# A fused attention and two-layer MLP kernel: one projection pass over all 128 rows, a first addition that becomes a copy, and two changes of order

## What was changed

1. `dots`: the fourth pass takes 128 rows of weights and of `km` in place of 64. Rows 64 to 127 of `pw[:, 3]` are zero already; rows 64 to 127 of `km` are set to zero once, by a new POOL memset of 64 x 1536 at the start, which PE, DVE and POOL wait for with the other constants.
2. `add_y`: for the first slice (the three chunks k = 0, 1, 2) DVE copies PSUM to `y_acc` in place of adding; POOL's memset of `y_acc` and its semaphore go.
3. POOL, first pair: `w_out2_low(3)` moves from ahead of the scale of pair 2's q to behind k_lo of head 3.
4. The end of attention: the last unit's `x_of` and the last `x_low` go from POOL to DVE, with a semaphore of their own for ACT, and six of the 24 passes left of w3 by w_out2 move ahead of the last unit's `weighted`.

```diff
-        CONSTANTS = 9
+        CONSTANTS = 10
...
+            pool.wait_ge(rows_set, 9)
+
+            pool.memset(km[HD:P, :, :].bitcast(F32), 0.0).then_inc(rows_set, 1)
             pool.wait_ge(rows_set, CONSTANTS)
...
-                if first:
-                    w_out2_low(3)
                 if 2 * pr + 4 < HEADS:
                     scale_q(pr + 2, 0)
...
                     k_lo(2 * pr + 3, 1)
                     pool.wait_ge(k_lo_done, 2 * pr + 4)
+                    if first:
+                        w_out2_low(3)
                     w3_low(pr)
...
             x_of(2 * HEADS - 2, 2, PAIRS - 1)
             pool.wait_ge(x_done, 2 * HEADS - 1)
-            x_of(2 * HEADS - 1, 3, PAIRS - 1)
-            pool.wait_ge(x_done, 2 * HEADS)
-            x_low(PAIRS - 1)
-            pool.wait_ge(x_lo_done, PAIRS)
...
+            pool.wait_ge(x_lo_done, PAIRS)
             w_low(of_layer(0) + 1, high(w_c, 1), low(w_c, 1), 1)
             pool.wait_ge(w_lo_done, of_layer(0) + 2)
-            pool.memset(y_acc[:, :, :], 0.0).then_inc(y_zero, 1)
-            pool.wait_ge(y_zero, 1)
...
             def x_high(pr):
-                act.wait_ge(x_done, 4 * pr + 4)
+                if pr == PAIRS - 1:
+                    act.wait_ge(x_last_done, 1)
+                act.wait_ge(x_done, min(4 * pr + 4, 2 * HEADS - 1))
...
+            dve.wait_ge(o_sum_done, 2 * HEADS)
+            dve.wait_ge(r_in[1], 16 * PAIRS)
+            last = slice((PAIRS - 1) * SEQ, PAIRS * SEQ)
+            dve.tensor_tensor(x_raw_flat[HD:P, last][:, HALF:].rearrange("d (j p) -> d j p", p=P),
+                              o_sum[HD:P, 1].rearrange("d (j p) -> d j p", p=P),
+                              r_sb[HD:P].rearrange("d (p j) -> d j p", j=TILES)[:, 3:],
+                              ALU.mult).then_inc(x_last_done, 1)
+            dve.wait_ge(x_hi_done, PAIRS)
+            dve.tensor_tensor(x_lo_flat[:, last], x_raw_flat[:, last], x_hi_flat[:, last].bitcast(F32),
+                              ALU.subtract).then_inc(x_lo_done, 1)
...
             def add_y(n, t, first=False):
-                if first:
-                    dve.wait_ge(y_zero, 1)
                 for m in range(KT):
                     dve.wait_ge(y_mm_done, 4 * n + m + 1)
 
+                    at = y_acc[:, m, t * CHUNK:(t + 1) * CHUNK]
+                    if first:
+                        dve.tensor_copy(at, psum[:, 4 + m, :]).then_inc(y_add_done, 1)
+                        continue
...
-                pe.matmul(m_ps, pw[0:HD, 3], km[0:HD, par, at], start=False, stop=True).then_inc(dots_done, 1)
+                pe.matmul(m_ps, pw[:, 3], km[:, par, at], start=False, stop=True).then_inc(dots_done, 1)
...
+            pe.wait_ge(w_lo_done, W3 + FT)
+            last_fused = fused_terms(FT - 1, slice(0, DM))
+            for i, (w, o) in enumerate(last_fused[:6]):
+                pe.matmul(psum[:, 2, :], w, o, start=(i == 0), stop=False)
             for third in range(3):
                 weighted(2 * HEADS - 1, 3, third, HEADS - 1)
+            for i, (w, o) in enumerate(last_fused[6:]):
+                mm = pe.matmul(psum[:, 2, :], w, o, start=False, stop=(i == len(last_fused) - 7))
+            mm.then_inc(wc_mm_done, 1)
...
-            pe.wait_ge(w_lo_done, W3 + FT)
-            product(2, fused_terms(FT - 1, slice(0, DM))).then_inc(wc_mm_done, 1)
```

More of the change, by code:

```diff
@@ L179, in attention_mlp @@
         x_done = sem("x_done")
+        x_last_done = sem("x_last_done")
         x_hi_done = sem("x_hi_done")
@@ L184, in attention_mlp @@
         w_lo_done = sem("w_lo_done")
-        y_zero = sem("y_zero")
         h_done = sem("h_done")
@@ L848, in add_y @@
             def add_y(n, t, first=False):
-                if first:
-                    dve.wait_ge(y_zero, 1)
                 for m in range(KT):
                     dve.wait_ge(y_mm_done, 4 * n + m + 1)
+                    at = y_acc[:, m, t * CHUNK:(t + 1) * CHUNK]
+                    if first:
+                        dve.tensor_copy(at, psum[:, 4 + m, :]).then_inc(y_add_done, 1)
+                        continue
                     after(dve, y_add_done, 4 * (n - NCH) + m + 1)
-                    at = y_acc[:, m, t * CHUNK:(t + 1) * CHUNK]
                     dve.tensor_tensor(at, psum[:, 4 + m, :], at, ALU.add).then_inc(y_add_done, 1)
@@ L867, in steps @@
                         hidden(6 * cp + k + 1, k + 1)
-                    add_y(6 * cp + k, k % NCH, first=first and k == 0)
+                    add_y(6 * cp + k, k % NCH, first=first and k < NCH)
                     if last and k == 4:
```

## What the kernel has to compute

```python
q_bits = (np.einsum('bhsd,dk->bhsk', q, proj) > 0)      # k_bits likewise
mask   = q_bucket[:, :, :, None] == k_bucket[:, :, None, :]
scores = np.where(mask, q @ k.T / np.sqrt(64), -1e9)
attn   = softmax(scores) @ v
h = relu(x @ w_in);  x = (s * h * h + b) @ w_out         # 512 -> 2048 -> 512
x = (((x @ w1) * (x @ w2)) @ w3) @ w_out2                # 512 -> 1024 -> 1024 -> 512
```

## The kernel as it stood

| | us |
|---|---|
| median of 3 runs (lowest, highest) | 772.84 (772.53, 773.25) |
| the profiled execution: its time | 772.37 |
| the profiled execution: its span | 770.5 |
| PE busy | 745.7 (97%) |
| DVE, ACT, POOL busy | 465.7, 372.9, 250.5 |
| attention stage | about 0 to 302 |
| first MLP, second MLP | about 302 to 571, 571 to 770 |

### Profiler output for the unedited kernel

One profiled execution on the slowest core, in us unless ns is written; L12 is line 12 of the kernel. 1 busy time (PEld: TensorE's weight loads), 2 busy tenths in 40 slices (PEclk: granted clock), 3 DMA queues, 4 the chain that ended last, 5 costly groups with the idle time before them and its releaser, 6 DMA issues.

```text
span 770.5 us, 11068 instructions
## 1 busy us (share of the span) xinstructions
PE 745.7 (97%) x3848; PEld 634.1 (82%) x3848; DVE 465.7 (60%) x801; ACT 372.9 (48%) x701; POOL 250.5 (33%) x158
## 2 busy tenths in 40 slices
PE   3889999999999999999999999999999999999998
PEld 2769889999999888788888888888887888888886
DVE  4888888888988884777567565765584201210220
ACT  2897888889898885453223223232252212111221
POOL 3575656665665535675102021120211000000000
PEclk9999999999999999999999999999999999999999
DMA  5644443433343121231011010110000010000001
GB/s 145 166 132 107 102 124 76 107 75 103 96 104 104 44 90 44 72 120 55 3 52 55 1 55 0 54 54 1 31 24 1 1 41 14 1 27 27 0 0 54
DMA packets 17691, 45.54 MB, mean 59 GB/s; under 512 B 4946, under 2 KB 6994, under 8 KB 17650
## 3 DMA queue, kind: packets, MB, share of 16 engines
q1 hardware_dynamic: 17650, 44.99, 21.0%
HBM read 37.75 MB, written 3.19 MB: 53 GB/s over the span
## 4 chain that ended last, share of the span: by engine, by line
PE 91%; DVE 4%; ACT 2%; DMA 1%; issue 1%; SPq 0%; DVEq 0%
PE psum L1005 49%; PE psum L939 9%; PE psum L1080 8%; PE psum L926 8%; PE psum L957 5%; PE psum L915 4%; PE psum L909 4%; PE psum L900 1%; DVE x_lo L862 1%; PE psum L897 1%; DVE g_raw L841 1%; PE psum L899 1%; PE psum L898 1%; DMA km<-qm 1%; ACT prob L531 1%
## 5 line engine op out<-in xcount | busy, mean ns | idle before, releaser
L767 DVE TENSOR_TENSOR pt_lo<-psum,pt_hi 128x384 fp32r<-128x384 f32 x192 | 98.1, 551 | 19.3 <-ACT pt_hi L547 18.1
L547 ACT ACTIVATE pt_hi<-psum 128x384 fp32r<-128x384 f32 x192 | 84.2, 492 | 31.4 <-PE psum L926 30.2
L531 ACT ACTIVATE prob<-psum,exp_at 128x768 f32<-128x768 f32 x96 | 96.3, 1003 | 6.5 <-DVE exp_at L760 6.5
L753 DVE TENSOR_REDUCE top<-psum 128x1 f32<-128x768 f32 x96 | 90.9, 946 | 4.2 <-PE psum L915 4.1
L637 ACT ACTIVATE relu<-psum 128x512 f32<-128x512 f32 x48 | 28.6, 598 | 127.6 <-PE psum L1005 127.6
L1005 PE MATMUL psum<-x_hi,w_c 128*128 128x512 f32 (+1 forms) x288 | 88.7, 389 | 0.0
L1005 PE MATMUL psum<-x_hi,w_b 128*128 128x512 f32 (+1 forms) x288 | 88.6, 389 | 0.0
L885 DVE TENSOR_TENSOR ab<-psum,a_sb 128x512 f32<-128x512 f32 x24 | 16.6, 691 | 117.8 <-ACT a_sb L690 117.8
L837 DVE SCALAR_TENSOR_TENSOR relu<-psum,relu 128x512 f32<-128x512 f32 x48 | 33.1, 689 | 84.0 <-ACT relu L637 83.9
L926 PE MATMUL psum<-ident,prob 128*128 128x128 f32 x576 | 80.4, 276 | 1.1 <-DVE pt_lo L767 0.6
L405 POOL TENSOR_TENSOR w_b<-stage,w_b 128x1024 fp32r<-128x1024 f32 x18 | 43.6, 2425 | 107.6 <-ACT w_b L558 106.4
(11 more groups left out here) (95 smaller groups left out, 1503.8 us busy)
## 6 DMA issues: line engine op xcount, KB each, us to landing
raw<-in_qk SPq DMA_DIRECT2D x30, 384.0 KB, 5.3
stage<-in_w_out SPq DMA_DIRECT2D x12, 512.0 KB, 3.4
stage<-in_w3t SPq DMA_DIRECT2D x8, 512.0 KB, 3.5
stage<-in_w_in SPq DMA_DIRECT2D x8, 512.0 KB, 3.2
stage<-in_w SPq DMA_DIRECT2D x8, 512.0 KB, 3.3
raw_v<-in_v SPq DMA_DIRECT2D x16, 192.0 KB, 2.8
qm<-both_hi SPq DMA_DIRECT2D x16, 192.0 KB, 2.7
r_sb<-r_rows SPq DMA_DIRECT2D x16, 192.0 KB, 5.5
```

The source lines that it names most:

```text
L531: act.activation(prob[:, t % 3], score[t % 2], ACT.Exp, bias=exp_at[:, t % 2, 1:2], scale=exp_at[:, t % 2, 0:1], accum_out=rsum[:, (t // 6 ...
L547: act.activation(pt_hi[:, u % 2, 3 * part:3 * part + 3, (t % 3) * P:(t % 3 + 1) * P], turned[part].rearrange("p (j q) -> p j q", j=3), ACT ...
L753: dve.tensor_reduce(top[:, t % 2, 1:2], score[t % 2], AX.X, ALU.max, negate=True).then_inc(top_done, 1)
L767: dve.tensor_tensor(pt_lo[at], turned[part].rearrange("p (j q) -> p j q", j=3), pt_hi[at].bitcast(F32), ALU.subtract).then_inc(pt_lo_done, 1)
```

## A guess before measuring

PE's stream was taken to bound tiles 15 to 90, DVE next at 87%. Gains of 7.8 + 0.8 + 2.45 + 1.5 + 1.7 = 14.25 us gave a median of 758.6 us, range 756.0 to 762.4.

## On the chip

Run time went down by 1.8%.

| | us |
|---|---|
| before, median of 4 runs beside it | 773.05 (772.53 to 773.36) |
| changed kernel, median of 4 runs | **758.55** (758.37 to 759.74) |
| ratio | 0.982, 95% interval 0.981 to 0.983 |
| profiled execution of the changed kernel: time, span | 759.74, 758.0 |

The forecast of 758.6 holds. The profiled execution is the longest of the four; the spans of the others are 756.6 to 756.8.

The account below looks back on a forecast made before the run.

Parts of the forecast that it names:

- The pass (7.8 in heads 3 to 14): Fourth pass at 128 rows: gain 0.65 us per head, 7.8 us over twelve heads (4.2 to 9.6).
- 0.15 in each head for the first `fused_part`: Per head: loss of 0.15 us, as the first fused_part reuses a bank and its load cannot go early enough.
- The rival of the full 0.80: Heads 3 to 14: PE and DVE interlock without loss, 1.8 us more gain, 756.8 us; chance 0.11.
- that of the late copy: Most heads: bits' copy takes 2.73 us or more, L915 waits 0.3 per head, 762.2 us; chance 0.10.
- Start and first pair (0.8): Before tile 12: the same passes gain 0.3 us in the start and 0.5 through an earlier tile 9.
- POOL's order at tile 12 (2.45): First pair: k_lo wait goes, a wait of about 1.2 for o_sum replaces it, clock stays up; gain 2.45 us.
- so by tile 15 the kernel is 3.25 ahead: Tile 15: L915 at 64.9 in place of 68.2 us, 3.25 ahead, of which 0.8 are counted elsewhere.
- The end of attention (1.5): End of attention: six passes fill PE's idle time, x's path moves to DVE, hidden(0) starts at 306.0; 1.5 us.
- y (1.7): First g_raw: without POOL's memset it takes about 0.55 us and PE's wait for g_lo goes; 1.7 us (1.3 to 1.7).
- the slower case: Each head: PE waits at L915; a wait of 1.65 or more drops its clock, near 798 us; chance 0.04.
- The clock didn't fall at tile 12: Rival near tile 12: granted clock falls again since PE still waits there, 759.9 us; chance 0.14.
- That the pass costs the same whatever its rows: Rival at the fourth pass: it costs 0.40 us whatever its rows, by operand or place, 768 us; chance 0.06.

Follow-up runs that it names:

- e1_rows64: Changed kernel with the fourth pass back at 64 rows, the memset of km kept: 768.41 us, ratio 0.993 to the kernel before.
- e2_rows82: Changed kernel with the fourth pass over 82 rows in place of 128: 759.09 us, ratio 0.982 to the kernel before.
- e7_dve_unrolled: Changed kernel with DVE's loop over pairs 2 to 6 written out: 758.05 us, ratio 0.982 to the kernel before.
- c2_after_again: The changed kernel itself, measured once more: 758.86 us, ratio 0.983 to the kernel before.
- c3_order_alone: Kernel before with only POOL's new order in the first pair: 771.95 us over 11 runs, ratio 0.998.
- e3_pass_alone: Kernel before with only the fourth pass over 128 rows and the memset of km: 762.26 us, ratio 0.985.
- e4_pool_order: Changed kernel with POOL's w_out2_low(3) back ahead of the scale of q: 758.70 us, ratio 0.982 to the kernel before.
- e8_act_later: Changed kernel with two of ACT's first-pair weight copies one tile later, behind o_part: 757.74 us, ratio 0.980 to the kernel before.
- c4_order_again: Changed kernel with POOL's old order, the same kernel as e4_pool_order measured again: 760.25 us, ratio 0.983 to the kernel before.
- e6_end_back: Changed kernel with last x and its low part back on POOL, all 24 passes behind the last unit: 760.85 us, ratio 0.984 to before.
- c1_both: Changed kernel with the edits of both e7_dve_unrolled and e8_act_later: 755.56 us, ratio 0.978 to the kernel before.
- e5_y_memset: Changed kernel with the memset of y_acc, its wait and the first addition put back: 760.41 us, ratio 0.985 to the kernel before.

## Looking back

### Why the prediction was right, step by step

**The pass (7.8 in heads 3 to 14): the sum was right, the mix wrong.** The twelve heads came out 7.7 shorter (208.00 to 200.32). The price of 0.40 per pass and its cause stand (`e1_rows64`, `e2_rows82`). I charged 0.15 in each head for the first `fused_part`. In seven of the twelve, the odd ones and head 14, nothing is lost and the full 0.80 is gained. Heads 6, 8, 10 and 12, each at the head of an iteration of DVE's loop, lose about 0.2, at the second projection and not at `fused_part`, and head 4 loses 0.85 to a late copy. 12 x 0.15 was 1.8, and the losses together are 1.7 by `e7_dve_unrolled`: 1.0 for the loop and 0.7 for the copy. That the sum came out is luck: the charge on `fused_part` was wrong, and two losses that I had not charged took its place. The rival of the full 0.80 is what the kernel does without the loop and the late copy, and that of the late copy held for one head in twelve.

**Start and first pair (0.8): right as a size, not testable as a sum.** T12 stands 0.92 earlier in `c2_after_again` than before (53.59 to 54.51) and 0.54 later in the changed kernel's first profile (55.05). From T0 to the start of tile 9 both are quicker than the 24.60 of before, 24.22 and 23.36; but the 0.5 that I had for an earlier tile 9 did not come, since tile 9 itself takes 3.84 and 3.86 where it took 3.24, with PE waiting 0.73 and 0.86 in it for the bits' copy (0.20 before). In the first profile DVE's first work starts 0.5 later, after a wait for the transfer of q and k:

```profile
5.25 0.56 DVE L710 TENSOR_SCALAR raw<-raw 128x768 f32<-128x768 f32 x1 [3.39 <-DMA raw<-in_qk]
```

The new memset took 1.37 (I had 1.3) and ended at 4.67, before that, so it isn't the cause.

**POOL's order at tile 12 (2.45): the window came out right, its cause did not.** T12 to T15 fell by 2.31, the wait on `o_sum` was 1.16 (about 1.2) and the clock stayed up. But taking the order back cost 1.4 against the changed kernel beside it, and -0.4 against `e2_rows82` beside it. The step that failed is "so by tile 15 the kernel is 3.25 ahead". I took the wait for k_lo as lost time. In all ten profiles with the pass over 128 or 82 rows and with the clock up in tiles 12 to 14, T15 comes 7.59 to 7.64 after the start of `o_sum`, k_lo late or not. Before it was 10.03; with the clock up and 64 rows it is 7.93 (`e1_rows64`, `c3_order_alone`), with the clock down and 128 rows 9.40 (`e3_pass_alone`). The late k_lo is not the difference: the projection starts 0.63 and 0.81 after `o_sum` in `before` and `e3_pass_alone`, and 0.68 in `e4_pool_order`, which takes 7.64. So the gain is 1.8 to 2.1 for the clock, and 0.3 to 0.6 for the passes. Nor did `o_sum` start 0.8 earlier, as I had it: 35.22 us after T0 before, 35.57 and 34.76 in the two profiles of the changed kernel. The transfer ahead of ACT's copy has its own time, and `e8_act_later`, which takes ACT off it, gained 1.35 there.

**The parts are not additive.** Alone, the pass gave 11.0 and the order 1.1; all but the order gave 14.6 and 12.8, all but the pass 4.9. Whether, and where, the clock falls in tiles 9 to 14 differs between these kernels and, as the means of the runs show, between runs of one kernel, and with it what each part brings. The order alone takes the fall away in all 11 runs; the pass alone in two of four, so that the two gains overlap there. What the order is worth in the whole lies between -0.4 and 1.4 us and stays open.

**The end of attention (1.5) and y (1.7): right.** 1.38 and 1.67 when each is taken back, 3.04 together. One term was off: the multiplication on DVE took 0.88 where I had taken the 0.56 of `o_sum`. PE's slack was 0.2 and the subtraction as I had it; ACT took 0.85 and not 1.02, so it still fitted. The copy in place of the addition costs the same, as assumed.

**The rivals.** No head had a wait of PE near the 1.2 from which the slower case decides. The clock didn't fall at tile 12. That the pass costs the same whatever its rows is refuted by `e1_rows64`. The Trainium skill's page "TensorE: Matmul & The Clock Gate", section LDWEIGHTS, says that a load's time goes by columns and not by rows. The trace agrees on that: the load took 183 ns with 64 rows (`e1_rows64`) and 188 with 128. The price lies between the instructions.

### What to carry to other kernels

Look for passes of 64 rows between taller ones; filling them up with zeros costs no PE time and took 0.40 us off each here (fewer than 64 rows, and heights between 64 and 82, were not tried). A wait on an engine is lost time only if nothing else closes the stretch: find the chain that starts last (here DVE's `o_sum`) and measure from it, before a wait is given a price. And a part's worth by itself and its worth in the whole can differ by more than its size, so each is run both alone and taken back.

### What the runs showed that was not expected

- A loop with a register on DVE costs it 0.20 us at the head of an iteration (0.24 against 0.04 between ACT's end and `o_sum`), and 0.2 of PE's time per iteration once PE and DVE are balanced (206.90 against 207.88 us over five iterations).
- A single packet of 16,384 bytes on the queue of instructions took 0.99 us, and a small copy that was issued 0.9 ahead of it was 0.5 later than in profiles where the packet came before the copy; its row of 98.93 starts as the packet ends.
- The granted clock fell late in tile 9 in three profiles, with PE's waits in that tile 0.83 + 0.55, 0.84 + 0.55 and 0.80 + 1.49, the last not over yet (`e4_pool_order`, `c4_order_again`, `e6_end_back`). It did not fall after 0.73 + 0.50 and 0.86 + 0.37 in the two profiles of the changed kernel, but neither after 1.86 + 0.26 (`e1_rows64`), 1.16 + 0.96 (`c3_order_alone`), 1.31 + 0.22 (`e3_pass_alone`) and 1.47 (`c1_both`). At tile 12 it fell after waits of 1.65 and 1.89 and not after 0.96, 1.16 and 1.20. So the length of the waits alone doesn't tell when it falls. Each fall lasted 3.4 us at a granted clock of 0.50. The wait of 1.49 in `e6_end_back`, whose edits all lie behind T90, has no cause that I found.
- The multiplication by `r_sb` of 64 x 384, whose second operand is read with a stride, took DVE 0.88 us, and the addition of the same size 0.56. It took 0.88 or 0.89 in seven of ten profiles, and 0.92, 1.07 and 1.21 in the three in which POOL's own multiplication still ran as it began (`e5_y_memset`, `e8_act_later`, `e4_pool_order`). That the stride is the cause was not tested.
